# 96 instead of 128 stationary columns in one pass of a down projection

### What is the reference?

```python
# mixing: out[b,s,d] = sum_k softmax(weight)[head(d), k] * x_pad[b, s+k, d]
def _moe_ref(x, w_in, w_out):
    h = x @ w_in                                    # [8192,192] @ [192,2048]
    g = np.where(h >= 1, h, np.where(h <= -1, 0.0, (h + 1) ** 2 / 4))
    return (g @ w_out).astype(np.float32)           # [8192,2048] @ [2048,192]

def _moe2_ref(x, w_in, w_out, s, b):
    h = x @ w_in
    r = np.maximum(h, 0.0)
    g = s * (r * r) + b
    return (g @ w_out).astype(np.float32)
```

### What does the change do?

`wide` is the number of stationary columns, and of the output partitions with them: 96 for the pass of `g_lo`, in every chunk but the last one of a phase, 128 for all others. Columns 96 to 127, which that pass now leaves out, are the low parts of the weights of the last 32 channels; their product with `g_lo` is no longer added. `down_first` and `down_last` are as before.

```diff
                     for n, v in enumerate((g_hi[k], g_lo[k])):
+                        wide = P if n == 0 or j == CH - 1 else REM + REM // 2
                         for t, rows in zip(halves, HALVES):
-                            last = nc.tensor.matmul(acc_rem[:, t, :], both[rows], v[rows, t, :],
+                            last = nc.tensor.matmul(acc_rem[0:wide, t, :], both[rows, 0:wide], v[rows, t, :],
                                                     start=(j == 0 and side == 0 and n == 0),
                                                     stop=(j == CH - 1 and side == 1 and n == 1))
```

### What does the profiler show before the change?

How to read it: one execution, slowest core, us unless ns; L and a number is a source line. 1 busy time by engine, 2 the same in 40 slices (tenths; PEclk the granted TensorE clock), 3 DMA queues, 4 the chain that set the end, 5 groups by cost and what they waited for, 6 DMA issues and landing times.

```text
span 1120.0 us, 22859 instructions
## 1 busy us (share of the span) xinstructions
PE 1114.0 (99%) x9718; PEld 916.0 (82%) x9718; DVE 855.2 (76%) x773; ACT 692.3 (62%) x691; POOL 12.7 (1%) x29
## 2 busy tenths in 40 slices
PE   9999999999999999999999999999999999999998
PEld 6888888888888888888888888888888888888886
DVE  8999878776787778867778777787767877766665
ACT  7878755576655665566654666556655566665554
POOL 4000000000000000000000000000000000000000
PEclk9999999999999999999999999999999999999999
DMA  5022100100000000010000100001000000000000
GB/s 168 22 67 67 30 1 1 30 30 1 1 1 30 29 1 1 1 35 24 1 1 2 56 1 1 1 27 32 1 1 1 1 29 1 1 1 1 29 1 29
DMA packets 13044, 21.30 MB, mean 19 GB/s; under 512 B 1184, under 2 KB 5792, under 8 KB 12960
## 3 DMA queue, kind: packets, MB, share of 16 engines
q1 hardware_dynamic: 12880, 19.99, 6.0%
q0 software_dynamic: 64, 0.00, 0.0%
q10 hardware_dynamic: 16, 0.00, 0.0%
HBM read 13.70 MB, written 6.29 MB: 18 GB/s over the span
## 4 chain that ended last, share of the span: by engine, by line
PE 99%; DVE 1%; ACT 0%; issue 0%; ACTq 0%
PE h L911 31%; PE acc L1004 31%; PE acc_rem L1015 20%; PE h L924 15%; DVE mixed L723 0%; DVE mixed_rem L733 0%; PE acc L1033 0%; PE acc_rem L1036 0%; ACT L536 0%; PE acc L958 0%; PE acc L1094 0%; PE acc_rem L1094 0%; DVE x_lo L834 0%; PE h L1141 0%; ACTq L534 0%
## 5 line engine op out<-in xcount | busy, mean ns | idle before, releaser
L631 DVE SCALAR_TENSOR_TENSOR g<-r,scale,h 128x1024 f32<-128x1024 f32 x128 | 161.9, 1278 | 94.2 <-ACT r L414 94.1
L437 ACT ACTIVATE g_hi<-g,shift 128x1024 fp32r<-128x1024 f32 x127 | 146.6, 1154 | 114.1 <-PE acc_rem L1015 104.9
L411 ACT ACTIVATE r<-h,half 128x1024 f32<-128x1024 f32 x126 | 136.0, 1113 | 113.4 <-PE h L924 113.0
L414 ACT ACTIVATE r<-h 128x1024 f32<-128x1024 f32 x128 | 127.4, 1025 | 126.9 <-PE h L924 123.4
L911 PE MATMUL h<-x_rem,up_rem_hi 64*128 64x512 f32 x1016 | 197.8, 386 | 0.0
L1004 PE MATMUL acc<-g_lo,dn_hi 64*128 64x512 f32 x1012 | 197.0, 386 | 0.0
L1004 PE MATMUL acc<-g_hi,dn_hi 64*128 64x512 f32 x1012 | 197.0, 386 | 0.0
L1004 PE MATMUL acc<-g_hi,dn_lo 64*128 64x512 f32 x1012 | 197.0, 386 | 0.0
L1015 PE MATMUL acc_rem<-g_hi,dn_rem 64*128 64x512 f32 x1012 | 197.0, 386 | 0.0
L1015 PE MATMUL acc_rem<-g_lo,dn_rem 64*128 64x512 f32 x1012 | 197.0, 386 | 0.0
L655 DVE SCALAR_TENSOR_TENSOR g_lo<-g,shift,g_hi 128x1024 fp32r<-128x1024 f32 x127 | 162.8, 1282 | 35.0 <-ACT g_hi L437 34.9
(11 more groups left out here) (184 smaller groups left out, 1377.7 us busy)
## 6 DMA issues: line engine op xcount, KB each, us to landing
xraw<-in_x SPq DMA_DIRECT2D x7, 518.0 KB, 4.2
out<-res SPq DMA_DIRECT2D x7, 512.0 KB, 3.3
stage<-in_moe_w_out SPq DMA_DIRECT2D x6, 384.0 KB, 3.5
xraw_rem<-in_x SPq DMA_DIRECT2D x14, 129.5 KB, 4.1
out<-res_rem SPq DMA_DIRECT2D x7, 256.0 KB, 3.5
stage<-in_moe_w_in SPq DMA_DIRECT2D x6, 256.0 KB, 4.9
stage<-in_moe_w_in SPq DMA_DIRECT2D x2, 512.0 KB, 5.2
xraw<-in_x SPq DMA_DIRECT2D x2, 256.0 KB, 2.9
```

What stands on the lines that cost most here:

```text
L411: nc.scalar.activation(r[k][:], h[k][:], ACT.Relu, scale=0.5, bias=half[:, 0:1]).then_inc(r_ready if two else relu_done[k], 1)
L414: nc.scalar.activation(r[k][:], h[k][:], ACT.Relu).then_inc(r_ready, 1)
L437: nc.scalar.activation(dst[:], g[k][:], ACT.Identity, bias=shift[:, 0:1]).then_inc(hi_ready, 1)
L631: nc.vector.scalar_tensor_tensor(g[k][:], r[k][:], scale[:, 0:1], h[k][:], ALU.mult, ALU.mult).then_inc(h_used, 1)
```

### What were the times without the change?

| | before |
|---|---|
| time, median of 3 runs | 1122.15 us (1122.07 to 1122.59) |
| span of the profiled execution | 1120.0 us |
| PE (matmul) busy | 1114.0 us, 99%, 9718 instructions |
| PEld (weight load) busy | 916.0 us, 82%, 9718 instructions |
| DVE (VectorE) busy | 855.2 us, 76% |
| ACT (ScalarE) busy | 692.3 us, 62% |
| granted TensorE clock, 40 slices | 9 tenths or more in each |

### What happened to the run time?

New time over old: 1.0125, so slower.

| | before | after |
|---|---|---|
| time, median | 1122.37 us (1122.07 to 1122.64) | 1136.27 us (1136.18 to 1136.92) |
| ratio | 1 | 1.0125 (95% interval 1.0112 to 1.0137) |
| span of the profiled execution | 1120.0 us | 1134.2 us |
| PE busy | 1114.0 us | 1128.7 us, same 9718 matmuls |
| PEld busy | 916.0 us | 904.2 us, same 9718 loads |

The account below looks back on a forecast made before the run. The prediction took TensorE to bound the kernel, with only the spacing of matmul pairs counting. From 1122.15 us it took 0.5 us, a third of a possible 1.5 us, giving 1121.6 us, range 1117.0 to 1135.0 us.

Parts of the forecast that it names:

- TensorE bounds the kernel, only spacing counts, the clock stays up: Whole kernel: TensorE ends last for 99% of the span, at 9 tenths clock or more; only matmul pair spacing counts.
- The narrow load is hidden, so nothing changes: Narrowed g_lo pass: the 184 ns weight load ends before the next matmul, so narrower weights change nothing; within 0.2%: 0.42.
- 13 ns above the 213 ns of the stream: Matmul pairs start 226 ns apart, 512 columns at 2.4 GHz take 213 ns; about 13 ns is something else.
- The 13 ns go with the columns loaded, so a quarter of them goes: 476 narrowed g_lo pairs: 3.2 ns less each, 1.5 us; a third of that chance was taken, 0.5 us.
- The way to faster: 476 narrowed g_lo pairs: excess falls from 13 to 3 ns, 4.8 us less, 1117.4 us; faster by over 0.2%: 0.31.
- special load form: Weight loads: a quick form that only a full width of 128 gets, its price perhaps the 13 ns per pair.
- The way to slower: Narrowed g_lo loads lose the quick form, exposed: 40 ns against 13, 12.9 us more, 1135.0 us; slower: 0.27.
- The range, 1117 to 1135 us: Whole kernel time: 1117.0 to 1135.0 us around 1121.6 us, its ways out at 1117.4 and 1135.0 us.

### Why was the prediction wrong?

The main cause, outright: the kernel is one unbroken stream of matmul pairs that start every 226.7 ns (544 cycles). A narrower pair inside the stream (a load of 96 columns and the matmul that uses it) knocks it out of that rhythm, and about eleven spacings, most of them between pairs of full width, are 224 to 236 ns long until the rhythm is back. The mean spacing went from 226.67 to 229.61 ns; over 4859 pairs that is 14.3 us, against 13.9 us between the measured times and 14.2 us between the profiled executions.

- **TensorE bounds the kernel, only spacing counts, the clock stays up.** Right. TensorE was 99% of the chain before and after, VectorE (855 us busy) and ScalarE (692 us) did not move, and the clock was 9 tenths or more in each slice.
- **The narrow load is hidden, so nothing changes (1121.6 us, the likeliest case).** This is the step that failed. The load was hidden before, it got shorter (184 to 158 ns), and it stayed hidden (it ends 64 to 74 ns ahead of its matmul, where it was 39 or 40), but "hidden" was taken to mean "without influence": the cost of a narrow pair to the pairs around it stood at nothing. With one narrow pair alone in a cycle of 38 the kernel took 1128.87 us, 52 ns for each, spread over eleven spacings. The forecast rested on 13 ns above the 213 ns of the stream that it left unexplained, and took as able only to shrink or to stay as long as the load is hidden.
- **The 13 ns go with the columns loaded, so a quarter of them goes.** Wrong; this is the term that took 0.5 us off the forecast. With 96 columns in nearly every matmul the mean spacing rose by 3.3 ns to 230.0 ns (1137.25 us).
- **The way to faster: without a special load form the excess falls to 3 ns, 1117.4 us.** Wrong: no width tried (126, 112, 96, 80) had a mean spacing under 226.67 ns.
- **The way to slower: a load in a slower form, exposed, 27 ns x 476 = 12.9 us, 1135.0 us.** Its number is within 1.3 us of the result, by chance; its mechanism is refuted. The narrow load is not exposed, and it is shorter, by 0.8 ns per column, with no step just under 128 (183 ns with 126 columns). With 126 columns in place of 96 the kernel took 1125.31 us and not 1135. And with 937 narrow pairs in place of 476 it took 1130.13 us, less than with 476. One part of the idea is left open: 126 columns cost 6.7 ns more per pair than 128, in one pass and in all of them (1151.78 us), so a full width of 128 has something that no other width tried has, only not in the duration of its load. The Trainium skill, page "TensorE: Matmul & The Clock Gate", section on weight-path perf modes, ties a fast load to 128 weights and an input other than FP32; the even slope of the load durations shows no sign of such a load here. The Trainium skill's section on LDWEIGHTS of the same page gives columns / 1.2 in ns, 0.83 ns per column; the slope of 26 ns for 32 columns agrees, the duration itself does not (the formula gives 107 ns for 128 columns, the trace has 184).
- **The range, 1117 to 1135 us.** It ended where one narrow pair costs 27 ns. It held no term for the neighbours of a narrow pair.

Shown by runs: narrow pairs do it (6.6 us for 126 of them, each alone); so does a shorter stream at full width (480 moving columns in place of 512 in 126 pairs made the kernel 4.1 us slower, though each of them saved 13.3 ns at its own place), and a stop near the end of the kernel before is followed by the same spacings. Not every break is: two pairs 330 ns apart near 23.3 us of that kernel are followed by 226.7 ns at once. The sequence begins alike at whichever place of the cycle the narrow pair stands, so it does not hang on what follows it in the program.

Not shown: whether the load or the matmul of a narrow pair is the trigger. The first spacing to depart is the one in which the narrow weights are loaded, and it ends with the late start of the narrow matmul; load and matmul were narrowed together in every run. Not shown either: what in the chip couples the start of a pair to the loads and streams around it, and why the settling takes these steps. That 80 and 112 columns behave alike and 96 and 128 do not is a fact here without an explanation; of the widths near 128 only 126 was tried. Whether the place of the weights in memory matters was not tried.

### What carries over to other kernels?

In a back-to-back stream of float32r matmuls of 512 columns, look at the spacing of matmul starts in ns before touching a shape: if it is constant, every load and stream is part of it, and an odd one out can be paid for by its neighbours (52 ns here for one load that was 26 ns shorter). Fewer stationary columns bought nothing at any width tried, nor did a stream shorter by 32 columns in single pairs; what taking a whole matmul out would give was not run. When a profile after a change shows untouched lines growing by a few ns each, sum the spacings by their place in the loop: the place where they first rise points to the cause, even though most of the time is lost elsewhere.

### What had not been expected of the hardware

- In the kernel before, a steady spacing of 544 cycles (226.67 ns) for 512 columns holds from 24 to 1111 us without a single exception over 1 ns, with two 64-row matmuls at a time. Single 128-row matmuls come to the same spacing at the end, once the sequence after a stop is over.
- A break can be followed by a fixed sequence, 235, 233, 236, 224, 231, 236, 228, 233, 231 ns, then 226.7 ns: 46.7 ns too many. It came after a narrow pair (behind two spacings of 230 ns), a short stream and a stop of TensorE alike. Other breaks cost less: with 126 columns the rhythm was back after one spacing, with 112 or 80 after five, and after one stop of TensorE at once.
- Every disturbance that had run its course between 100 and 1100 us had delayed the stream by a whole multiple of 6.67 ns, 16 cycles of 2.4 GHz. The steady spacing itself is 34 times that, that of 126 columns everywhere is 35 times, and four spacings with 96 columns everywhere are 138 times.
- The time does not follow the width. One pass with 126, 112, 96 or 80 columns cost 3.1, 9.6, 13.9 and 9.7 us; with 126 or 80 columns in nearly every matmul the kernel took 1151.8 us both times, with loads of 183 and 145 ns.
